# A recurrence, a gated mixture and a final layer on one core: sixteen-row gate, reordered first addition, earlier seventh product, maxima in other steps

## What was changed

1. The gate's weights lie as high and low part side by side. One product of 16 rows gives both (`wgh` and `wgl` times the same data), so that a block of tokens takes five matmuls in place of eight; the two halves are added by one more VectorE operation after the transposes.
2. At the first set, `seventh_product(0)` stands before the last down product of group 1.
3. In each set VectorE adds the first finished quarter between the low parts of tile 2 and tile 3. TensorE waits for tile 2 alone, does its part of the first quarter, and then waits for tile 3.
4. Maxima are taken elsewhere: two maxima of the output (`most_y`) in steps 1 and 7 of group 16 (before: 1 and 3), its scale in step 10 (8), `most_up` in steps 11 and 15 (7 and 11), `most_down` in step 3 (15), and for group 17 in the last set of group 15.

```diff
-        wgh = sb("wgh", [P, 3, E], F32R)
-        wgl = sb("wgl", [P, 3, E], F32R)
+        wg_parts = sb("wg_parts", [P, 3, 2, E], F32R)
+        wgh, wgl = (wg_parts[:, :, part, :] for part in range(2))
...
-                terms = [(wgh[:, 0, :], h0), (wgl[:, 0, :], h0), (wgh[:, 0, :], l0),
-                         (wgh[:, 1, :], h1), (wgl[:, 1, :], h1), (wgh[:, 1, :], l1),
-                         (wgh[:, 2, :], both_t), (wgl[:, 2, :], both_t)]
+                parts = [wg_parts[:, t].rearrange("p s e -> p (s e)") for t in range(3)]
+                terms = [(2 * E, parts[0], h0), (2 * E, parts[1], h1), (2 * E, parts[2], both_t),
+                         (E, wgh[:, 0, :], l0), (E, wgh[:, 1, :], l1)]
...
-                pe.wait_ge(s_flo, 4 * i + 4)
+                pe.wait_ge(s_flo, 4 * i + 3)
                 for s in range(NSUB):
                     if s == NSUB - 1 and i + 1 < ALL_SETS:
                         first_product(i + 1)
                     fast_down(i, 1, 1, [s], first=True)
+                    if s == 0:
+                        pe.wait_ge(s_flo, 4 * i + 4)
                     fast_down(i, 1, 0, [s], last=True)
...
             first_product(0)
+            seventh_product(0)
             down_product(FIRST_FAST * STEPS - 1, STEPS - 1, 1)
-            seventh_product(0)
...
                 fast_lo(i, 2, sums[:, 2, :])
+                fast_take(i, 0, 2 * j, g % 2, range(0, 1))
                 fast_lo(i, 3, up[:, bank_a, :])
-                fast_take(i, 0, 2 * j, g % 2)
+                fast_take(i, 0, 2 * j, g % 2, range(1, NSUB))
...
                 if ends and n in (1, 4):
                     most_y(0 if n == 1 else 3)
+                if ends and n == 5:
+                    most_down(g + 2)
...
                 fast_take(i, 1, 2 * j + 1, g % 2, range(NSUB - 1, NSUB))
...
-                    link(nc.vector.tensor_copy(prob[:].rearrange("p t e -> p (t e)"), misc[:, 0:NT * E]))
+                    both = misc[:, 0:NT * 2 * E].rearrange("p (t s e) -> p t s e", s=2, e=E)
+                    link(nc.vector.tensor_copy(prob[:], both[:, :, 0, :]))
+                    link(nc.vector.tensor_tensor(prob[:], both[:, :, 1, :], prob[:], ALU.add))
...
-                        if k in (1, 3):
-                            most_y(4 + k // 2)
-                        if k in (2, 8):
-                            y_scale(1 + k // 8)
-                            units(g, slice(1 + k // 8, 2 + k // 8))
+                        if k in (1, 7):
+                            most_y(4 + k // 7)
+                        if k in (2, 10):
+                            y_scale(1 + k // 10)
+                            units(g, slice(1 + k // 10, 2 + k // 10))
                     if g + 1 < GROUPS:
-                        if k in (7, 11):
-                            most_up(g + 1, k // 8)
-                        if k == 15:
+                        if k in (11, 15):
+                            most_up(g + 1, k // 15)
+                        if k == 3 and g > G1:
                             most_down(g + 1)
```

More of the change, by code:

```diff
@@ L277, in build @@
         mixes = sb("mixes", [P, NB, TB])
-        lrow = mixes.rearrange("p t n -> p (t n)")[0:E]
+        lrow = mixes.rearrange("p t n -> p (t n)")[0:2 * E]
         seventh = sb("seventh", [P, TB])
@@ L825, in octet @@
                             pool.wait_ge(s_wgh, 1)
-                            nc.gpsimd.tensor_tensor(wgl[:], wg_raw[:], wgh[:].bitcast(F32), ALU.subtract)\
+                            nc.gpsimd.tensor_tensor(wgl, wg_raw[:], wgh.bitcast(F32), ALU.subtract)\
                               .then_inc(s_wgl, 1)
@@ L1013, in at @@
                         act.wait_ge(s_lt, blk + 1)
-                        nc.scalar.activation(lrow[:, blk * TB:(blk + 1) * TB], misc[0:E, :], ACT.Copy)\
+                        nc.scalar.activation(lrow[:, blk * TB:(blk + 1) * TB], misc[0:2 * E, :], ACT.Copy)\
                           .then_inc(s_lrow, 1)
@@ L1626, in logits @@
                 both_t = x_of(xt, 0, blk)
-                terms = [(wgh[:, 0, :], h0), (wgl[:, 0, :], h0), (wgh[:, 0, :], l0),
-                         (wgh[:, 1, :], h1), (wgl[:, 1, :], h1), (wgh[:, 1, :], l1),
-                         (wgh[:, 2, :], both_t), (wgl[:, 2, :], both_t)]
-                for i, (lhs, rhs) in enumerate(terms):
-                    ins = nc.tensor.matmul(misc[0:E, :], lhs, rhs, start=(i == 0), stop=(i == len(terms) - 1))
+                parts = [wg_parts[:, t].rearrange("p s e -> p (s e)") for t in range(3)]
+                terms = [(2 * E, parts[0], h0), (2 * E, parts[1], h1), (2 * E, parts[2], both_t),
+                         (E, wgh[:, 0, :], l0), (E, wgh[:, 1, :], l1)]
+                for i, (rows, lhs, rhs) in enumerate(terms):
+                    ins = nc.tensor.matmul(misc[0:rows, :], lhs, rhs, start=(i == 0), stop=(i == len(terms) - 1),
+                                           skip_group_check=True)
                 ins.then_inc(s_lt, 1)
@@ L1645, in gate @@
                     for t in range(NT):
-                        ins = nc.tensor.transpose(misc[:, t * E:(t + 1) * E], lrow[:, t * P:(t + 1) * P],
-                                                  ident[0:E, 0:E])
+                        ins = nc.tensor.transpose(misc[:, t * 2 * E:(t + 1) * 2 * E], lrow[:, t * P:(t + 1) * P],
+                                                  ident[0:2 * E, 0:2 * E])
                     ins.then_inc(s_logit, 1)
```

## The computation

```python
def _moe_ref(x, w_gate, w1, w2):
    logits = x @ w_gate                      # x: 3072 x 320, 8 experts
    P = np.exp(logits - logits.max())
    for _ in range(8):
        P /= P.sum(1, keepdims=True) + 1e-09
        P /= P.sum(0, keepdims=True) + 1e-09
        P *= N / E
    for e in range(E):
        h = np.maximum(x @ w1[e], 0.0)       # w1[e]: 320 x 1024
        out += P[:, e:e + 1] * (h @ w2[e])   # w2[e]: 1024 x 320
    return out

def _moe2_ref(x, w_in, w_out):               # w_in: 320 x 2048
    h = x @ w_in
    g = np.where(h > 0.0, h, np.exp(np.minimum(h, 0.0)) - 1.0)
    return g @ w_out

# x is the output of a recurrence over 768 steps (4 x 8 heads of 40)
# result = _moe2_ref(_moe_ref(recurrence(...)))
```

## Where the time went without the edit

| what | value |
|---|---|
| time, median of 3 | 2013.55 us (2011.05 to 2014.32) |
| the profiled execution's own time | 2014.36 us |
| its span | 2012.5 us |
| TensorE busy | 1991.6 us, 99% |
| VectorE busy | 1406.1 us, 70% |
| ScalarE, GpSimd busy | 993.6 us, 541.3 us |
| load of one group's `w2` (640 KB), issue to landing | 5.6 us, median |
| one `most_down` (L2287), one `fast_take` of a quarter (L2262) | 1476 ns, 544 ns |
| granted TensorE clock, 1685 to 1700 us | 0.89 (1.00 in the stretches on both sides) |

### Profiler output for the unedited kernel

How to read it: one execution, slowest core, us unless ns; L and a number is a source line. 1 busy time by engine, 2 the same in 40 slices (tenths; PEclk the granted TensorE clock), 3 DMA queues, 4 the chain that set the end, 5 groups by cost and what they waited for, 6 DMA issues and landing times.

```text
span 2012.5 us, 37550 instructions
## 1 busy us (share of the span) xinstructions
PE 1991.6 (99%) x14954; PEld 1329.1 (66%) x14954; DVE 1406.1 (70%) x2653; ACT 993.6 (49%) x1851; POOL 541.3 (27%) x546
## 2 busy tenths in 40 slices
PE   9999999999999999999999999999999999999999
PEld 8999998788875555555555555555555555655555
DVE  7888877654757766666666666666667677877776
ACT  6777777532345444344344344444344444545443
POOL 7877777410443111021021021111110101001010
PEclk9999999999999999999999999999999999999999
DMA  8444444312130000010100000100101101010001
GB/s 125 71 78 79 78 71 71 92 53 61 32 90 1 30 30 1 29 30 1 30 24 6 30 1 29 30 1 30 30 1 30 29 1 30 1 30 1 1 25 55
DMA packets 194370, 72.20 MB, mean 36 GB/s; under 512 B 153232, under 2 KB 189584, under 8 KB 194192
## 3 DMA queue, kind: packets, MB, share of 16 engines
q1 hardware_dynamic: 194192, 69.76, 15.7%
HBM read 61.88 MB, written 7.86 MB: 35 GB/s over the span
## 4 chain that ended last, share of the span: by engine, by line
PE 93%; DVE 4%; POOL 1%; ACT 1%; issue 1%; DMA 0%; SPq 0%; DVEq 0%; ACTq 0%
PE up L1722 19%; PE up L1676 12%; PE yps L1783 9%; PE yps L1784 9%; PE yps L1785 9%; PE up L1729 7%; PE yps L1695 4%; PE yps L1697 4%; PE yps L1696 4%; PE yps L1392 3%; PE up L1407 2%; PE up L1357 2%; PE up L1392 1%; PE yps L1439 1%; PE misc L1439 1%; PE up L1415 1%
## 5 line engine op out<-in xcount | busy, mean ns | idle before, releaser
L1783 PE MATMUL yps<-w2h_top,hh_top 128*128 128x320 f16 x1344 | 401.6, 299 | 3.4 <-DVE hh_rest L2247 1.9
L1785 PE MATMUL yps<-w2h_top,hh_rest 128*128 128x320 f16 x1344 | 401.8, 299 | 0.0
L1784 PE MATMUL yps<-w2h_rest,hh_top 128*128 128x320 f16 x1344 | 401.7, 299 | 0.0
L2262 DVE SCALAR_TENSOR_TENSOR tok<-yps,share,tok 128x320 f32<-128x320 f32 x672 | 337.7, 544 | 80.7 <-PE yps L1785 68.1
L1083 ACT ACTIVATE up<-up 128x512 f32<-128x512 f32 x252 | 146.7, 582 | 343.7 <-PE up L1722 339.6
L2247 DVE SCALAR_TENSOR_TENSOR hh_rest<-hl_raw,hh_top 128x512 f16<-128x512 f32 x168 | 118.4, 705 | 137.3 <-ACT hh_top L1095 137.3
L1783 PEld LDWEIGHTS yps<-w2h_top,hh_top 128*128 128x128 f16 x1344 | 131.0, 97 | 112.3 <-issue 34.8
L1722 PE MATMUL up<-xl_slots,w1h_top 128*128 128x512 f16 x672 | 200.8, 380 | 1.2 <-ACT up L1083 1.2
L2247 DVE SCALAR_TENSOR_TENSOR hh_rest<-up,hh_top 128x512 f16<-128x512 f32 x168 | 115.4, 687 | 112.9 <-ACT hh_top L1095 112.9
L1095 ACT ACTIVATE hh_top<-hl_raw 128x512 f16<-128x512 f32 x168 | 105.1, 626 | 141.2 <-DVE hl_raw L2254 141.1
L1784 PEld LDWEIGHTS yps<-w2h_rest,hh_top 128*128 128x128 f16 x1344 | 131.3, 98 | 63.0
(11 more groups left out here) (293 smaller groups left out, 4310.5 us busy)
## 6 DMA issues: line engine op xcount, KB each, us to landing
w2l_raw<-in_moe_w SPq DMA_DIRECT2D x16, 640.0 KB, 5.6
w1l_raw<-in_moe_w SPq DMA_DIRECT2D x32, 256.0 KB, 3.1
xr<-x_dram SPq DMA_DIRECT2D x12, 512.0 KB, 4.0
w1l_raw<-in_moe_w SPq DMA_DIRECT2D x32, 128.0 KB, 3.6
wp<-in_w SPq DMA_DIRECT2D x24, 160.0 KB, 3.2
rp<-in_r SPq DMA_DIRECT2D x24, 160.0 KB, 3.3
vp<-in_v SPq DMA_DIRECT2D x24, 160.0 KB, 3.6
raw<-in_a SPq DMA_DIRECT2D x24, 160.0 KB, 3.6
```

What stands on the lines that cost most here:

```text
L1783: nc.tensor.matmul(o, h_top[:, tile, c], wh, start=first, stop=False)
L1784: nc.tensor.matmul(o, h_top[:, tile, c], wl, start=False, stop=False)
L1785: ins = nc.tensor.matmul(o, h_rest[:, tile, c], wh, start=False, stop=last)
L2262: nc.vector.scalar_tensor_tensor(out=acc, in0=yps[:, s, 0:DM], scalar=share[:, buf, blk * NSUB + s:blk * NSUB + s + 1], in1=acc, op0=ALU.m ...
```

## Measured

Change in run time: -0.93%.

The changed kernel took 1995.59 us (median of 4, 1993.98 to 1996.66), beside 2013.93 us for the kernel before (2011.05 to 2017.65): ratio 0.9907, 95% interval 0.9889 to 0.9925. It is 18 us faster. The forecast was 2013.8 us, no change, between 2009.0 and 2018.0.

The account below looks back on a forecast made before the run. TensorE is busy 99% of the span, so only shortening its own stream or few waits counts. Gains of 7.4 us against 7.6 for stall and clock: 2013.55 - 7.4 + 7.6, about 2013.8 us, between 2009.0 and 2018.0.

Parts of the forecast that it names:

- the waits for low parts and for additions: TensorE's waits, nearly all in the first sets of group 2: 3.4 us in all, finer waits take perhaps 1.
- The stall of 7.1 us: Group 16's first low part: VectorE's maximum waits for group 17's down weights, so TensorE stands still some 7.1 us.
- the clock behind it: After TensorE's standstill in group 16, a lower granted clock may cost 0.5 us more than it does now.
- the wait of 2.4 us: TensorE's wait in group 16: the moved maximum of the output takes about 1.4 us from it.
- The gate: Logit products: three fewer of 0.23 us each in six blocks take away 4.2 us.
- the seventh product: Set ahead of the last down product, it lets ScalarE's copy start earlier and should remove TensorE's 1.2 us wait.
- VectorE's extra addition: In the gate, one more addition on VectorE may give back 0.4 us.
- its rival: Around group 17's load: the stall is hidden, only the gains stand, 2006.2 us; faster by over 0.2% given 0.18.

## Looking back

### Why the prediction was wrong

**The main cause was taken for small.** The change made the kernel 18 us faster (ratio 0.9907), and some 10 of them come from the smallest-looking part: the first quarter's addition between the two low parts, together with the finer wait. This part alone took the kernel before from 2013.0 to 2003.8 us. In 80 of the 84 sets TensorE had waited 0.13 us at the start of the second half for VectorE's addition of the first quarter, which came behind the low part of tile 3. The prediction summed "the waits for low parts and for additions" from the rows of TensorE's waits, 3.4 us, nearly all of it in the first sets of group 2, and expected 1 of it. That finer waits shorten such waits was right; their size and their place were read in the wrong rows: the term put at 1 us measured 10.2 us by the trace. A row of a 512-column matmul is 0.38 us long and the next one starts 0.22 us behind it, so a wait up to 0.16 us leaves no idle time in these rows. The loads of weights do show it: 70 idle times of 0.43 us between 700 and 1600 us, put down to "issue", which are gone after the change. The set period says it plainly too: 12.94 us before, 12.81 after. The Trainium skill, "Perfetto Trace Analysis", section "Identifying the Most-Contended Engine", says that TensorE's matmul busy share is no good measure of how near it is to its peak. The trace agrees: 99% busy before and 99% after, with 18 us less.

**The two halves are unequal, and what counts is what comes last.** With the finer wait alone the kernel took 2012.9 us, no change; with the addition moved alone 2007.3 us. Before, TensorE's last releaser is the addition, so that a finer wait for the low part gives nothing. With the addition moved, the low part is last; TensorE then starts 0.05 us after the end of its releaser in place of 0.12, which gives 0.07 a set, and the finer wait gives the other 0.05. These delays stand in each of sets 4 to 80, and they fit the periods (12.94, 12.86, 12.81). Why the addition releases TensorE 0.07 us later than the low part does was not found out.

**The stall of 7.1 us does not exist.** The prediction took the load issued at 1679.04 us for group 17's down weights, let VectorE's maximum wait for it, and let TensorE stand still for 7.1 us behind that (its own times, 1689.2 - 1682.01, give 7.2). It was group 18's load. The description of the kernel ahead of the prediction has it wrong in the same way: the load of group g waits for `split_tasks(g - 1)`, the sum over the groups before g - 1, that is for the last split of group g - 2, whose buffer it takes. The four loads of the final layer's down weights are issued at 1519.1, 1596.8, 1679.0 and 1767.8 us before, one for each of groups 16 to 19; group 17's had landed some 75 us before VectorE came to its maximum. With the maxima moved and nothing else, no such wait appeared and the kernel gained 2.7 us by the trace. This step cost the forecast 7.1 us and 0.5 for the clock behind it, and it turned a gain into "no change". Four issues of the loads and four groups, counted in the trace, would have shown it.

**Group 16: the wait right, the clock wrong.** The forecast took 1.4 us from the wait of 2.4 us, and 1.0 us stayed, as forecast. It let the clock fall further, behind the stall that did not come. In fact the clock came back: around the wait of 2.4 us the granted clock had averaged 0.79 in 8 us (part of them at 1.2 GHz, with 2.4 GHz on both sides), and with a wait of 1.0 us it stayed at 1.00, 1.7 us more. The next step gives back 0.4, so that a wait of 1.4 us less was worth 2.6 us.

**The gate and the seventh product: right.** The gate was put at 4.2 us less 0.4 for VectorE's extra addition. With the gate's part alone 4.2 us were measured up to the last logits and next to nothing was given back; the time went from 2013.9 to 2010.7 us. The seventh product ahead of the last down product was put at 1.2 us; from the first product of group 2 to the first set's first product with the last 64 input channels 1.34 us are gone, with the wait for ScalarE's copy.

The sum by the traces: 10.2 (first quarter) + 4.1 (gate) + 1.3 (seventh product) + 2.7 (maxima) = 18.3, against 18.8 us between the two spans. Without the supposed stall the forecast would have read 2006.2 us, the faster time that it named as its rival; the measured time lies another 10.6 us below that. The hidden wait makes 9.2 of them (10.2 where 1 was forecast), and the maxima, with the clock that came back, 1.3 (2.7 where 1.4 was).

What stays open: sets 2 and 3, where VectorE also weighs and takes maxima, last 27.4 to 28.8 us together, differently from execution to execution; 0.9 us of the gain lie there and were not told apart from that.

### What to carry to other kernels

Where a kernel repeats a stage, take the period of the repetition from the start times, and compare the distance of each matmul from the one before with its usual distance; an engine that is shown busy can hide a wait of 0.1 us a round, and some 80 rounds made it the largest term here. When two operations of one engine stand between another engine and its work, only the later one ends the wait: reorder and split the wait together, and order alone or wait alone gives a part or nothing. Before a wait for a load is put on the path, count the issues of that load in the trace and say which group each belongs to.

### What the runs showed of the hardware

- **A short wait can cost clock as well.** Around a wait of 2.4 us TensorE was granted 0.79 of its clock over 8 us (1.7 us lost); with a wait of 1.0 us in the same place it was granted all of it. All five traces with the wait of 2.4 us show this (0.77 to 0.79 around it), and none of the three with 1.0 us.
- **Eight more rows of output cost nothing.** Logit products with 512 columns of data stand 0.23 us apart with 8 columns of weights and with 16.
- **Some of VectorE's operations last as long as GpSimd's beside them.** In the run with the first quarter's part alone, near 545 us:

```profile
544.86 1.36 DVE L2423 TENSOR_SCALAR colsum<-colsum 128x8 f32<-128x8 f32 x1
544.90 1.29 POOL L870 TENSOR_TENSOR mixes<-xr 128x512 f32<-128x512 f32 x1 [6.75 <-ACT xr L974]
```

  The same operation in the kernel before, in the same place but with GpSimd's a little later:

```profile
544.57 0.17 DVE L2420 TENSOR_SCALAR colsum<-colsum 128x8 f32<-128x8 f32 x1
```

  It took 1.36 us beside GpSimd's operation and 0.17 without. Not every operation is slowed: at 972.16 us VectorE's addition of a finished quarter, which reads the down product's bank, took its usual 0.54 us beside a `TENSOR_TENSOR` of GpSimd from 972.10 to 973.50. Where the slowing falls on the normalisation TensorE waits 0.8 to 1.2 us more near 550 us, and so four of the six experiments' traces stand 1.1 to 1.4 us later there. The Trainium skill, "GPSIMD Engine Reference", section "Specifications" (row on SBUF interfaces), says that GpSimd shares them with VectorE, and that it contends with VectorE's instructions in a 2-port mode or with two inputs in SBUF. The trace agrees that the two get in each other's way; the operation slowed here has 8 elements and a single tile as its input, and in which mode it ran no run shows.
